# Fused attention and two MLPs: reordered work around tile 0, projections one pair earlier, and a separate end of the last tile

## What was changed

It has four parts. In the transition from tile 0's first MLP to its second, TensorE finishes the downs of tile 0 first, computes tile 1's value blocks 0 to 3, and puts blocks 4 and 5 and a score behind the second MLP's first pair of ups; ScalarE and VectorE get the matching orders (y1 split earlier, input split, scaling, transposes and the inverse later or elsewhere). Tile 2's scaling and input split move from pair 6 to pair 5 of tile 1's first MLP. The second batch's six projection units move from pairs 1 to 6 to pairs 0 to 5 of tile 21. The last tile's second MLP sums in y1_bank instead of yx_bank, and its last pair goes through ReLU, square and split in two halves of 512.

```diff
# TensorE
             for p in range(PAIRS - LAG, PAIRS):
-                if p == PAIRS - 1:
-                    value(1, 0, 0)
-                    value(1, 1, 0)
                 for e in range(2):
                     down(0, 2 * p + e, first_pair(-1, p))
-            for c in range(2, KC):
-                value(1, c, 0)
-            next_score(2, 2)
-
             def between_second_up(p, e):
+                if p == 1 and e == 0:
+                    next_score(2, 2)
+                    value(1, 4, 0)
+                    value(1, 5, 0)
                 if (p, e) == (3, 0):
                     next_score(2, 3)
...
+            for c in range(4):
+                value(1, c, 0)
             pe.wait_ge(y1_lo_done, 1)
...
                 def between_first(p, e):
-                    if project and 1 <= p <= 6 and e == 2:
-                        if p == 1:
+                    if project and p < KV_UNITS and e == 2:
+                        if p == 0:
                             pe.wait_ge(exp_done, SUB * N)
-                        project_unit(1, p - 1)
+                        project_unit(1, p)
...
             last = TILES - 1
-            second_half(last, source(0), lambda: pe.wait_ge(y2_copied, last), before=1)
-            for p in range(PAIRS - LAG, PAIRS):
-                for e in range(2):
-                    down(1, 2 * p + e, second_pair(last, p))
+            def last_down(f):
+                w = slice(3 * FF + 128 * f, 3 * FF + 128 * f + 128)
+                half = slice(f % 2 * 512, f % 2 * 512 + 512)
+                return three_passes(y1_bank, (w_hi[:, w], w_lo[:, w]),
+                                    (act_hi[f // 2 % 4][:, half], act_lo[f // 2 % 4][:, half]),
+                                    f == 0, f == FC - 1)
+            pe.wait_ge(y1_lo_done, last + 1)
+            for f in range(FC):
+                n = second_pair(last, f // 2)
+                if f % 2 == 0:
+                    pe.wait_ge(h_read, n - 1)
+                up_end = last_up(f, n)
+                if f == FC - 2:
+                    up_end.then_inc(last_block_done, 1)
+                elif f % 2 == 1:
+                    up_end.then_inc(h_done, 1)
+                if f < 2 * LAG:
+                    down(1, f - 2 * LAG + FC, n - LAG)
+                    continue
+                if f % 2 == 0:
+                    pe.wait_ge(act_split, n - LAG + 1)
+                down_end = last_down(f - 2 * LAG)
+                if f % 2 == 1:
+                    down_end.then_inc(act_used, 1)
+            for f in range(FC - 2 * LAG, FC):
+                if f < FC - 2:
+                    if f % 2 == 0:
+                        pe.wait_ge(act_split, second_pair(last, f // 2) + 1)
+                else:
+                    pe.wait_ge(last_split, f - FC + 3)
+                down_end = last_down(f)
...
# ScalarE, first MLP of tile 21
-                    if project and 1 <= p <= 6:
-                        kv_hi(1, p - 1)
+                    if project and p < KV_UNITS:
+                        kv_hi(1, p)
# ScalarE, transition
             split_pt_hi(1, 2)
+            y1_hi(0, PAIRS - 1, PAIRS - 1, in_hi[0][:, :])
             split_pt_hi(1, 4)
-            y1_hi(0, PAIRS - 1, PAIRS - 1, in_hi[0][:, :])
-            split_x_hi(1, 0, 1)
...
                 if p == 0:
                     next_exp(2, 2)
+                    split_x_hi(1, 0, 1)
...
-                if p == 6:
+                if p == 5:
                     split_x_hi(2, second_pair(0, PAIRS), 0)
# ScalarE, end
-            for p in range(PAIRS):
+            for p in range(PAIRS - 1):
                 rectify(p, second_pair(last, p), PAIRS * last + p)
                 square(p, second_pair(last, p))
                 if p == LAG - 1:
                     copy_y2(last - 1)
-            copy_y2(last)
+            p, n = PAIRS - 1, second_pair(last, PAIRS - 1)
+            act.wait_ge(square_done, PAIRS * TILES - 2)
+            act.wait_ge(act_split, n - 1)
+            for e in range(2):
+                half = slice(512 * e, 512 * e + 512)
+                if e == 0:
+                    act.wait_ge(last_block_done, 1)
+                else:
+                    act.wait_ge(h_done, n + 1)
+                nc.scalar.activation(relu[:, p % 2, half], h_bank[p % 2][:, half], ACT.Relu).then_inc(last_relu_done, 1)
+                act.wait_ge(last_relu_done, e + 1)
+                nc.scalar.activation(act_full[:, p % 2, half], relu[:, p % 2, half], ACT.Square)\
+                    .then_inc(last_square_done, 1)
+            copy_y2(last, y1_bank)
# VectorE, first MLP of tile 21
-                    if project and 1 <= p <= 6:
-                        kv_lo(1, p - 1)
+                    if project and p < KV_UNITS:
+                        kv_lo(1, p)
# VectorE, transition
-                if p == 6:
-                    split_pt_lo(1, 0)
+            split_pt_lo(1, 0)
             split_pt_lo(1, 2)
+            y1_lo(0, in_hi[0][:, :], in_lo[0][:, :])
             split_pt_lo(1, 4)
             turn(2, 0)
-            y1_lo(0, in_hi[0][:, :], in_lo[0][:, :])
-            scale_x(1)
+            turn(2, 1)
             next_max(2, 2)
-            turn(2, 1)
             for p in range(PAIRS):
                 if p == 1:
+                    scale_x(1)
+                if p == 1:
                     next_max(2, 3)
+                    turn(2, 2)
                 if p == 2:
-                    turn(2, 2)
-                    turn(2, 3)
+                    invert(2)
                 if 4 <= p <= 6:
                     next_max(3, p - 3)
                 split_square(0, p)
                 if p == 2:
                     next_max(3, 0)
-                    invert(2)
+                if p == 4:
+                    turn(2, 3)
             for p in range(PAIRS):
-                if p == 6:
+                if p == 5:
                     scale_x(2)
                 split_gelu(0, p)
# VectorE, end
-            for p in range(PAIRS):
+            for p in range(PAIRS - 1):
                 split_square(TILES - 1, p)
+            p, n = PAIRS - 1, second_pair(TILES - 1, PAIRS - 1)
+            dve.wait_ge(act_used, n - 3)
+            for e in range(2):
+                half = slice(512 * e, 512 * e + 512)
+                dve.wait_ge(last_square_done, e + 1)
+                nc.vector.tensor_copy(act_hi[p % 4][:, half], act_full[:, p % 2, half]).then_inc(last_hi_done, 1)
+                dve.wait_ge(last_hi_done, e + 1)
+                nc.vector.tensor_tensor(act_lo[p % 4][:, half], act_full[:, p % 2, half],
+                                        act_hi[p % 4][:, half].bitcast(F32), ALU.subtract).then_inc(last_split, 1)
```

## What the kernel has to compute

```python
kv_pool = kv.reshape(B, H // 4, 4, W // 4, 4, C).mean(axis=(2, 4))   # B=2, H=384, W=32, C=128
k = v = kv_pool.reshape(B, -1, C) @ w_sr                             # 768 keys
s = (q @ k.transpose(0, 2, 1)) / np.sqrt(C)                          # 12288 queries in each batch
a = np.exp(s - s.max(-1, keepdims=True))
a /= a.sum(-1, keepdims=True) + 1e-09
x = (a @ v).reshape(B * S, C)
h = x @ w_in                                                         # 128 x 2048
x = (h * (1.0 / (1.0 + np.exp(-1.702 * h)))) @ w_out                 # 2048 x 128
h = np.maximum(x @ w2_in, 0.0)
y = (h * h) @ w2_out
```

## Baseline

| | before |
|---|---|
| median of 3 runs | 2544.69 us (2544.58 to 2544.72) |
| profiled execution | 2544.58 us, span 2542.8 us |
| granted TensorE clock | 1.0 |
| TensorE busy | 2521.2 us, 99% of the span, 11352 matmuls |
| VectorE busy | 2168.6 us, 85% |
| ScalarE busy | 1721.0 us, 68% |
| GpSimd busy | 172.3 us, 7% |
| chain that ended last | PE 96%, DVE 2%, ACT 1%, issue 1% |

### One profiled run, no edit

One profiled execution on the slowest core, in us unless ns is written; L12 is line 12 of the kernel. 1 busy time (PEld: TensorE's weight loads), 2 busy tenths in 40 slices (PEclk: granted clock), 3 DMA queues, 4 the chain that ended last, 5 costly groups with the idle time before them and its releaser, 6 DMA issues.

```text
span 2542.8 us, 34547 instructions
## 1 busy us (share of the span) xinstructions
PE 2521.2 (99%) x11352; PEld 2112.6 (83%) x11352; DVE 2168.6 (85%) x2285; ACT 1721.0 (68%) x1984; POOL 172.3 (7%) x132
## 2 busy tenths in 40 slices
PE   8999999999999999999999999999999999999999
PEld 7788888888888888888888888888888888888887
DVE  8888888888888888888888888888888888888876
ACT  5666667666766667666676667666676667666666
POOL 6100000000000000000000000000000000000000
PEclk9999999999999999999999999999999999999999
DMA  6122111221122111211112111221112111221110
GB/s 217 34 63 74 45 45 47 73 61 45 45 62 59 38 37 39 66 44 38 38 42 67 40 37 37 56 56 37 37 42 66 41 37 37 55 56 37 34 38 9
DMA packets 69830, 129.23 MB, mean 51 GB/s; under 512 B 21920, under 2 KB 22176, under 8 KB 69792
## 3 DMA queue, kind: packets, MB, share of 16 engines
q1 hardware_dynamic: 69504, 128.61, 18.8%
q10 hardware_dynamic: 288, 0.13, 0.0%
HBM read 42.07 MB, written 12.68 MB: 22 GB/s over the span
## 4 chain that ended last, share of the span: by engine, by line
PE 96%; DVE 2%; ACT 1%; issue 1%; DMA 0%; SPq 0%; POOL 0%; ACTq 0%; DVEq 0%
PE sums L316 16%; PE sums L318 16%; PE sums L317 16%; PE h_bank L316 13%; PE h_bank L318 13%; PE h_bank L317 13%; PE s_bank L316 3%; PE s_bank L317 3%; PE s_bank L318 3%; DVE act_hi L865 0%; DVE act_lo L858 0%; DVE pooled L802 0%; DMA act_full<-kv_t 0%; DVE pt_lo L839 0%; ACT act_full L653 0%
## 5 line engine op out<-in xcount | busy, mean ns | idle before, releaser
L858 DVE TENSOR_TENSOR act_lo<-act_full,act_hi 128x1024 fp32r<-128x1024 f32 x768 | 992.1, 1292 | 28.1 <-ACT act_hi L641 1.8
L865 DVE CAST act_hi<-act_full 128x1024 fp32r<-128x1024 f32 x764 | 573.3, 750 | 197.3 <-ACT act_full L664 116.8
L653 ACT ACTIVATE act_full<-h_bank 128x1024 f32<-128x1024 f32 x384 | 394.8, 1028 | 390.4 <-PE h_bank L318 385.7
L316 PE MATMUL sums<-act_hi,w_hi 128*128 128x512 f32 x1536 | 598.3, 390 | 4.4 <-DVE act_lo L858 3.0
L318 PE MATMUL sums<-act_lo,w_hi 128*128 128x512 f32 x1536 | 599.5, 390 | 0.0
L316 PE MATMUL h_bank<-in_hi,w_hi 128*128 128x512 f32 x1532 | 598.2, 390 | 1.1 <-POOL in_lo L1023 1.1
L317 PE MATMUL sums<-act_hi,w_lo 128*128 128x512 f32 x1536 | 597.6, 389 | 0.0
L318 PE MATMUL h_bank<-in_lo,w_hi 128*128 128x512 f32 x1532 | 596.3, 389 | 0.0
L317 PE MATMUL h_bank<-in_hi,w_lo 128*128 128x512 f32 x1532 | 596.1, 389 | 0.0
L659 ACT ACTIVATE relu<-h_bank 128x1024 f32<-128x1024 f32 x384 | 392.6, 1022 | 188.0 <-PE h_bank L318 187.8
L664 ACT ACTIVATE act_full<-relu 128x1024 f32<-128x1024 f32 x384 | 407.6, 1062 | 10.6
(11 more groups left out here) (125 smaller groups left out, 1848.8 us busy)
## 6 DMA issues: line engine op xcount, KB each, us to landing
pt_lo<-turned SPq DMA_DIRECT2D x752, 96.0 KB, 2.2
inv_b<-inv_row SPq DMA_DIRECT2D x48, 256.0 KB, 4.3
y_t<-w_raw SPq DMA_DIRECT2D x48, 256.0 KB, 4.1
q_raw<-q_t SPq DMA_DIRECT2D x46, 256.0 KB, 4.0
kv_late<-kv_t SPq DMA_DIRECT2D x13, 512.0 KB, 4.8
relu<-w_all SPq DMA_DIRECT2D x8, 256.0 KB, 4.5
probs<-kv_t SPq DMA_DIRECT2D x3, 512.0 KB, 9.1
turned<-kv_t SPq DMA_DIRECT2D x3, 512.0 KB, 11.4
```

The source lines that it names most:

```text
L316: nc.tensor.matmul(out, w_parts[0], m_parts[0], start=start, stop=False)
L653: nc.scalar.activation(act_full[:, p % 2, :], h_bank[p % 2][:, :], ACT.Gelu_apprx_sigmoid)\
L858: nc.vector.tensor_tensor(act_lo[p % 4][:, :], act_full[:, p % 2, :], act_hi[p % 4][:, :].bitcast(F32), ALU.subtract).then_inc(act_split, 1)
L865: nc.vector.tensor_copy(act_hi[p % 4][:, :], act_full[:, p % 2, :]).then_inc(act_hi_done, 1)
```

## Measured

New time over old: 0.998, so close to no change.

| | before | after |
|---|---|---|
| median | 2544.69 us (2544.52 to 2544.89, 17 runs) | 2539.64 us (2539.49 to 2539.98, 17 runs) |
| span of the profiled execution | 2542.8 us | 2537.7 us |
| TensorE busy, matmuls | 2521.2 us, 11352 | 2518.3 us, 11352 |
| granted TensorE clock | 1.0 | 1.0 |

The kernel is 5.05 us faster, ratio 0.998 with a 95% interval of 0.9974 to 0.9986. The gain is real, and smaller than the 6.4 us of the sum. By the medians it is 0.198%, some 0.04 us short of the 0.2% by which the forecast split its chances: "within 0.2%" had 0.13, and "faster by over 0.2%" had 0.85. The interval of the ratio allows both.

The account below looks back on a forecast made before the run. TensorE, busy 99% of the span at clock 1.0, was taken as the bound; gains of 1.5 + 1.8 + 1.3 + 1.1 + 0.7 = 6.4 us took 2544.7 to 2538.3 us, range 2536.8 to 2540.2 us.

Parts of the forecast that it names:

- the sum: Five gains on TensorE's path, none in the steady tiles: 1.5 + 1.8 + 1.3 + 1.1 + 0.7 = 6.4 us.
- within 0.2%: Outcome for the whole kernel: time within 0.2% of the kernel before; chance 0.13.
- faster by over 0.2%: Outcome for the whole kernel: a gain of over 0.2%; chance 0.85.
- four terms: TensorE's waits removed: last tile's copy 1.5 us, last value unit 1.8, tile 2's input 1.3, last low part 1.1.
- the fifth: Tile 0's second MLP: with the inverse and one transpose moved, the wait for the exponential (0.84 us) shrinks: 0.7 us.
- Only TensorE's waits count: Whole kernel: no matmuls are removed, so only TensorE's few waits can be won, each about 0.2 us above its idle time.
- The last pair in halves: End of last tile: first half ready before TensorE asks, second while it works; 1.1 us won.
- The reordered transition: Tile 0's second MLP: ups start earlier, second split still ends near 82.4 us, most head start lost; 0.7 us won later.
- The step that failed: Tile 0's second MLP: moving the inverse and one transpose shortens the later wait for the exponential, counted as 0.7 us gain.
- strongest counter-case: Reordered start loses 1 to 2 us to TensorE's waits for VectorE, tile 2's input stays late: 2541.5 us; no separate chance.

## Review

### Why the sum was right in four terms and missed a loss in the fifth

The main cause of the measured gain: TensorE is busy 99% of the time at an unchanged clock, so the kernel can only win where TensorE waits, and the change takes away four single waits. By the starts of the same matmuls in both traces they were worth 1.83 us (the next batch's last value unit came late for that batch's first score, in tile 21's turn), 1.63 us (the last tile's first down waited for the copy out of the shared bank), 1.41 us (tile 2's input came late) and 1.09 us (TensorE ran dry before the last pair's low part). That is 5.96 us. The reordered start gives 0.88 us back: it wins 0.58 us by 88 us and loses 1.46 us behind that. This leaves 5.08 us, and the kernel won 5.05 us, from 2544.69 to 2539.64 us.

**Only TensorE's waits count, and each costs about 0.2 us more than its idle time.** Right, and a little short. The forecast priced the four waits at 1.8, 1.5, 1.3 and 1.1 us, and the starts show 1.83, 1.63, 1.41 and 1.09. The idle times were 1.55, 1.33, 1.14 and 0.80 us, so a wait costs nearly 0.3 us more than its idle time: besides the overlap that the forecast counted, the second matmul behind a wait starts about 0.1 us late (1193.63 and 1193.91 us, against 1191.36 and 1191.53 where there was no wait). With only the projections and tile 2's scaling moved one pair earlier the kernel took 2541.35 us, 3.3 us less than the kernel before timed beside it (2544.66 us), and the two waits by the starts come to 3.24. With only the separate last tile it took 2542.12 us, 2.5 us less, where the starts give 2.72.

**The last pair in halves: the first ready before TensorE asks, the second while it works.** Right. The two low halves ended at 2532.36 and 2533.43 us, and TensorE began on them at 2533.11 and 2533.79 without a gap. The halves make VectorE's work longer, 2 x (0.42 + 0.69) = 2.22 us instead of 0.70 + 1.23 = 1.93 us, but the first is there sooner. Counted from the start of the last up's last pass, the halves were ready after 2.87 and 3.94 us, and the whole one before after 4.54. Even the second half came sooner, because ScalarE's ReLU of the first half started 0.27 us ahead of that pass, and the ReLU of the whole pair 0.42 us behind it. The Trainium skill, "VectorE: DVE Perf Modes", in its section on the TRN2 errata, gives (N + 151)/0.96 ns for an fp32 tensor_tensor add of N elements, with 691 ns measured for 512; an estimate by it for 1024 is 1224 ns. The trace's subtractions agree, with 0.69 and 1.23 us.

**The reordered transition: most of the head start is lost, and 0.7 us is won at the wait for the exponential.** Right in the number up to that place, and roughly in the mechanism. The head start was lost whole. With the input split ahead of ScalarE's second ReLU, and 2.08 us of waiting for that input ahead of the split, TensorE waited 0.61 us for the ReLU, until 78.70 us. The second split ended at 82.78 us, against 82.46 before, and TensorE stood 0.32 us behind. The wait for the exponential then went almost whole: 0.84 us of idle time and 0.90 us by the starts, which left 0.58 us.

**The step that failed: nothing was set down for what the moved transpose holds back.** The forecast gave the transition a gain of 0.7 us and no cost behind it. It followed tile 0's second MLP to the wait for the exponential and stopped. It counted the move of tile 2's fourth transpose from pair 2 to behind pair 4 as relief for VectorE alone, and did not ask who waits for that transpose. Sixteen DMAs do, and it takes the SP queue 10.35 us to issue them one behind another. They started at 92.63 instead of 87.64 us. Before, the transposes had been done since 84.20 us and the moves waited for the inverse alone; the change made the inverse 4 us earlier and the transpose 8 us later. Before, the moves were done in time: ScalarE split the first of the moved weights at 103.26 us without a wait for them. Now ScalarE sat idle for 1.82 us until 104.59, and TensorE waited 0.23 us for the next activation and 0.69 us for the copy of the finished sum, with a slower restart each time. From 0.58 us ahead it fell to 0.88 us behind. That the time still fell into the forecast range owes nothing to this step: the range was wide enough for a loss that no term of the sum stood for. The Trainium skill, "Perfetto Trace Analysis", in its section on what DMA-bound means, names as one thing that can bound a DMA-bound kernel the sequencer that issues the DMAs, seen as a track solid with DMA slices. This kernel is not DMA-bound, but in this stretch the trace shows such a track, for 10.35 us.

The chip bears this out. With the whole change but the fourth transpose earlier, ahead of pair 3's split, the moves started at 86.64 us, the waits for the activation and the copy were gone, the first value of tile 2 started 1.48 us earlier, and the kernel took 2538.12 us: 1.5 us less than the change as made, and near the 2538.3 us that the sum had forecast without this loss. That it comes so near is in part luck, since two waits were priced 0.1 us too low and the transition 0.1 us too high. With the transition alone the kernel took 2545.60 us, 0.9 us more than before by the medians, and its trace holds both of these waits. So the transition as made is a loss, and the one transpose is its cause.

**The range, the chances and the strongest counter-case.** The measured 2539.64 us lies in the upper part of the forecast range, 2536.8 to 2540.2. A gain of over 0.2% had a chance of 0.85, and the measured one, 0.198%, just misses it: without the loss it would have been clear of it. The counter-case, that the reordered start would bring new waits, came about in kind, at about 1.5 us, but in the main through ScalarE and the DMAs, not through VectorE. One wait for VectorE did grow, from 1.23 to 1.58 us at 66 us, and is part of the lost head start. And tile 2's input was not late behind it: the scaling one pair earlier made up for that.

### What to carry to other kernels

Where the bound engine is 99% busy, list its single waits, price each by the starts of the instructions on both sides, and add them up: here each of four came out within 0.15 us. When an instruction is moved later to relieve its engine, follow its output past the stage at hand to the last reader, a DMA queue above all: a burst of moves that takes 10 us to issue uses up slack that no row of the compute engines shows. A reorder with a small gain at its own place should be judged some tiles later, after what it delayed has been consumed.

### What the runs showed of the hardware

- A VectorE subtraction of 128x1024 took 2.20 us at 80.58 us, while GpSimd ran one of its own (80.25 us, 1.45 us), against 1.23 us otherwise. Before the change it was the same at 80.26 us, beside one of GpSimd at 79.87. The Trainium skill, "SBUF — State Buffer", in its section on the two separate sides, says that a VectorE operation with two SBUF inputs and a GpSimd operation that reads SBUF lock the shared ports for a whole instruction, so that one blocks the other. The rows fit that, with 0.97 us added while GpSimd's operation, whose times are rough, had 1.12 us to go; no run here tried it apart.
- After a wait TensorE's second matmul of 512 columns starts 0.34 us behind the first (108.96 and 109.30 us), not 0.23 us, so each wait costs about 0.1 us more than the gap itself.
- Splitting an activation of 128x1024 in two made it 0.58 us for each half of a ReLU and 0.63 us for a square, against 1.03 and 1.06 us whole: each half costs 0.07 and 0.10 us more than half of the whole.
